# Two gated layers behind an attention: narrow v transfers issued by GpSimd, weights staged in idle buffers, and every engine's order laid anew

## The chip, the cores and the metric

One core of a Trainium2 chip runs the whole program. The metric is the time of one execution on the device in microseconds, the median over runs. The engines are TensorE (PE: matmuls and transposes), VectorE (DVE), ScalarE (ACT), GpSimd (POOL) and SyncE (SP). Each runs its own instructions in order; they meet through semaphores. In this kernel SyncE issues transfers and does nothing else, ScalarE issues a few at the start.

## The reference

```python
# attention: batch 2, 8 heads, 576 positions, 64 per head
q_d, k_d, v_d = means of 4 neighbouring positions of q, k, v
out_d = softmax(scale * q_d @ k_d.T) @ v_d            # 144 x 144
out_up = np.repeat(out_d, 4, axis=2)
mask = np.abs(pos[:, None] - pos[None, :]) < 4        # a band of 7
out_local = softmax(where(mask, scale * q @ k.T, -1e9)) @ v
x = (out_up + out_local)                              # as 1152 tokens x 512
# two gated layers, each w_in 512 x 2048 and w_out 2048 x 512
h = x @ w_in1
P = a[0] + a[1]*h + a[2]*h**2 + a[3]*h**3
Q = 1 + abs(b[0])*abs(h) + abs(b[1])*h**2
x = (P / (Q + 1e-6)) @ w_out1
h = x @ w_in2
out = (h * tanh(log1p(exp(h)))) @ w_out2
```

Inputs and output are float32.

## The kernel before

**Precision.** Each operand of the layers is held as a sum of two float16 parts, a head and a rest (`x_h`, `x_l`; `g_h`, `g_l`; the two parts of each weight). One product is three matmuls: head by head, head by rest, rest by head. The attention is computed in float32.

**Attention.** It is done in eight units m = 0 to 7: batch, half of the positions (288), and four heads (a "quad"). For a unit TensorE transposes q and k (`turn_q`, `turn_k`; three transposes each), makes the scores in the band (`score_local`) and of the means (`score_down`), transposes the probabilities (`turn_p`, `turn_d`) and multiplies by v (`out_local`, `out_down`). ACT empties banks and takes exponentials (`put_*`, `exp_*`), VectorE pools q and k, takes maxima, differences, sums and reciprocals and joins the two results (`join`). GpSimd pools v (`pool_v`: three additions, L1086 to L1090), multiplies the probabilities by the reciprocals (`norm_local` L1095, `norm_down` L1100) and makes the rest of x (`x_rest` L1107), after ACT made its head (`x_head` L769). For `out_local`, v lies in windows of 38 rows: 32 of its own and 3 from each neighbour (`load_windows`: two wide transfers, L446, and four narrow ones for the neighbours' rows, L448 to L451).

**Layers.** The tokens are cut in blocks: 256, 256, 256, 192, 192 in the first layer, 512, 384, 256 in the second. A tile q is one block and one or two columns of 128 of the 2048; there are 80, the first 40 in the first layer (8 to a block). `hidden` (L635) makes h of a tile, ACT and VectorE turn it into g (`first_reads`, `estimate`, `fraction`, `quotient`), ACT writes `g_h` (L822), GpSimd `g_l` (`rest`, L1123), and `output_first` (L658) or `output_second` (L681) adds the tile to y. TensorE runs hidden four tiles ahead of output (`LAG = 4`). A tile of block i needs `x_rest` of the units that its tokens come from.

**Weights.** Each layer's weights are 16 units of 128 x 1024 float32; an even unit is a piece of w_in, an odd one of w_out. SyncE loads a unit in a staging slot (`load_unit`, L466), ACT makes its head (`head_unit`, L777), and VectorE (`rest_unit`, L967) or GpSimd (L1113 and L1115) its rest. `SLOT` says which slot a unit uses; a slot is loaded again when the rest of its unit before is made. Slots 0 to 2 are buffers of their own (`raw`), 3 to 6 lie in `work`, which the tiles use later, and 7 to 9 in a region that attention uses until its end. Before the first tile ACT waits for the last unit of slots 3 to 6.

**Order.** What every engine does when is written out by hand in `PLACE`: for each engine and step a list of places, one for each unit. Places below 100 come before the tiles, in rising order; from 100 on they lie among the steps of the tiles (on GpSimd, place 100 + q is just before `rest(q)`; on TensorE two steps a tile, on VectorE six, on ACT three). `rest_unit` is with GpSimd where VectorE's list has `None`. SyncE goes through its whole list in order, and an issue that waits (for a buffer to be free) holds all that follow. `load_v(i)` from the third on waits for a `pool_v`, `load_q(m)` from the third on for transposes of `turn_q`.

## Time and profile before

| | |
|---|---|
| median of 3 runs | 496.24 us (493.97 to 498.06) |
| profiled execution: its own time | 494.09 us |
| its span, first to last instruction | 492.3 us |
| mean granted clock of TensorE | 0.989 |
| busy: PE, DVE, ACT, POOL | 453.2, 398.2, 301.8, 182.5 us |
| moved by DMA | 29.75 MB |

The profile is of one execution. A timeline's line says when a run of instructions started, how long it took, its source line and what it wrote and read, and in square brackets how long the engine stood idle before it and whose end released it. A stretch's line gives busy times by engine; the DMA share is the mean over the 16 DMA engines. The time outside the span (1.8 us here) belongs to the run's time.

### The profile page before, as it was taken

The page shows a single profiled execution, that of the slowest core. Times are in us where ns is not written, and L with a number is a line of the kernel's source. Part 1 is how long each engine was busy: PE and PEld are TensorE (multiplying, and loading weights), DVE is VectorE, ACT ScalarE, POOL GpSimd, SP SyncE. Part 2 cuts the span into 40 slices and gives each one's busy share as a digit, 9 for nine tenths or more (in the row PEclk, how much of TensorE's full clock was granted, in tenths as well). Part 3 has the DMA queues.
Part 4 walks back from the last instruction along what each step waited for, and adds up shares of the span by engine and source line. Part 5 has one row for each costly group of instructions (what it writes and reads, how often), then busy time and mean ns, then how long its engine had stood idle before and what let it go on. Part 6 is the DMA issues. An engine that isn't in the chain of part 4 may idle for free.

```text
span 492.3 us, 11376 instructions
## 1 busy us (share of the span) xinstructions
PE 453.2 (92%) x4496; PEld 330.5 (67%) x4496; DVE 398.2 (81%) x666; ACT 301.8 (61%) x545; POOL 182.5 (37%) x171
## 2 busy tenths in 40 slices
PE   4865788899999999898999999999999999999995
PEld 3654666788888888788988997444445555557662
DVE  3653969898899797999999877978778887878883
ACT  3533678587687667887879774544444555555542
POOL 4266484651333232865643222212122222222221
PEclk9999997899999999999999999999999999999999
DMA  8798697622000003341330000000000200000101
GB/s 183 154 142 244 191 199 175 162 69 70 1 3 2 3 2 104 114 127 45 106 110 1 1 2 2 0 2 0 1 0 3 85 1 0 1 2 1 65 1 43
DMA packets 45981, 29.75 MB, mean 60 GB/s; under 512 B 31336, under 2 KB 39528, under 8 KB 45928
## 3 DMA queue, kind: packets, MB, share of 16 engines
q1 hardware_dynamic: 44120, 28.58, 23.2%
q8 instruction: 36, 0.59, 0.5%
q10 hardware_dynamic: 1808, 0.44, 0.4%
q14 instruction: 17, 0.14, 0.1%
HBM read 26.65 MB, written 2.36 MB: 59 GB/s over the span
## 4 chain that ended last, share of the span: by engine, by line
PE 35%; issue 32%; POOL 12%; DVE 8%; SPq 6%; DMA 4%; ACT 3%; POOLq 0%; ACTq 0%; DVEq 0%
PE bank L635 13%; PE bank L658 12%; POOL g_l L1123 10%; DVE work L990 2%; PE bank L605 2%; DVE work L1028 2%; SPq L448 1%; DMA late<-in_k 1%; DMA late<-in_v 1%; PE bank L534 1%; DVE late L967 1%; PE bank L681 1%; DMA coef<-in_moe_b 1%; PE bank L502 1%; PE bank L561 1%
## 5 line engine op out<-in xcount | busy, mean ns | idle before, releaser
L1123 POOL TENSOR_TENSOR g_l<-work,g_h 128x512 f16<-128x512 f32 (+1 forms) x80 | 89.1, 1114 | 229.4 <-ACT g_h L822 211.2
L658 PE MATMUL bank<-g_h,w 128*128 128x256 f16 (+1 forms) x640 | 102.7, 264 | 7.3 <-POOL g_l L1123 6.0
L635 PE MATMUL bank<-x_h,w 128*128 128x256 f16 (+1 forms) x640 | 105.0, 268 | 1.0 <-DVE work L1004 1.0
L812 ACT ACTIVATE bank<-work,coef 128x512 f32<-128x512 f32 (+1 forms) x80 | 51.9, 649 | 75.0 <-DVE work L1000 66.1
L635 PE MATMUL bank<-x_h,late 128*128 128x512 f16 (+2 forms) x384 | 96.8, 326 | 0.0
L681 PE MATMUL bank<-late,g_h 128*128 128x512 f16 x288 | 92.1, 379 | 1.5 <-POOL g_l L1123 1.5
L635 PE MATMUL bank<-x_l,w 128*128 128x256 f16 (+1 forms) x320 | 85.6, 268 | 0.0
L658 PE MATMUL bank<-g_l,w 128*128 128x256 f16 (+1 forms) x320 | 84.5, 264 | 0.0
L658 PEld LDWEIGHTS bank<-g_h,w 128*128 128x128 f16 x640 | 61.3, 99 | 15.4 <-POOL g_l L1123 8.3
L635 PEld LDWEIGHTS bank<-x_h,w 128*128 128x128 f16 x640 | 62.3, 100 | 8.1 <-DVE work L1004 2.0
L635 PE MATMUL bank<-x_l,late 128*128 128x512 f16 (+2 forms) x192 | 62.6, 326 | 0.0
L635 PEld LDWEIGHTS bank<-x_h,late 128*128 128x128 f16 x384 | 37.6, 98 | 26.1
L681 PE MATMUL bank<-late,g_l 128*128 128x512 f16 x144 | 54.6, 379 | 0.0
L822 ACT ACTIVATE g_h<-work 128x512 f16<-128x512 f32 (+1 forms) x80 | 46.9, 586 | 8.5 <-DVE work L1028 6.3
L681 PEld LDWEIGHTS bank<-late,g_h 128*128 128x128 f16 x288 | 28.2, 98 | 34.9 <-POOL g_l L1123 2.5
L1018 DVE SCALAR_TENSOR_TENSOR work<-work,bank 128x512 f32<-128x512 f32 (+1 forms) x80 | 49.9, 624 | 0.0
L1022 DVE SCALAR_TENSOR_TENSOR work<-work,bank 128x512 f32<-128x512 f32 (+1 forms) x80 | 49.8, 623 | 0.0
L1000 DVE SCALAR_TENSOR_TENSOR work<-work 128x512 f32<-128x512 f32 (+1 forms) x40 | 47.9, 1197 | 0.0
L990 DVE SCALAR_TENSOR_TENSOR work<-work,coef 128x512 f32<-128x512 f32 (+1 forms) x40 | 39.1, 976 | 9.5 <-ACT work L798 9.4
L993 DVE TENSOR_SCALAR work<-work 128x512 f32<-128x512 f32 (+1 forms) x40 | 16.0, 400 | 35.0 <-ACT work L803 35.0
L706 ACT ACTIVATE late<-bank 128x288 f32<-128x288 f32 (+4 forms) x72 | 27.6, 414 | 22.2 <-PE bank L574 7.0
L1028 DVE SCALAR_TENSOR_TENSOR work<-work,coef 128x512 f32<-128x512 f32 (+1 forms) x40 | 38.0, 950 | 0.0
(99 smaller groups left out, 723.1 us busy)
## 6 DMA issues: line engine op xcount, KB each, us to landing
late<-in_v SPq DMA_DIRECT2D x16, 288.0 KB
raw<-in_moe_w_out SPq DMA_DIRECT2D x9, 512.0 KB, 6.0
raw<-in_moe_w_in SPq DMA_DIRECT2D x7, 512.0 KB, 5.6
late<-in_moe_w_in SPq DMA_DIRECT2D x7, 512.0 KB, 3.5
out<-w SPq DMA_DIRECT2D x9, 256.0 KB, 2.3
late<-in_k SPq DMA_DIRECT2D x15, 144.0 KB, 4.5
late<-in_moe_w_out SPq DMA_DIRECT2D x4, 512.0 KB, 3.8
late<-in_q SPq DMA_DIRECT2D x28, 72.0 KB, 2.7
```

Of the source, the lines that this page charges most:

```text
L635: last = pe.matmul(ps, w_in(l, wp)[:, kk, at], x[:, kk, t0:t0 + n], start=(kk == 0 and wp == 0 and x is x_h), stop=(kk == KD - 1 and wp == 1))
L658: last = pe.matmul(ps, w_out(0, wp)[:, f, 128 * d:128 * (d + 1)], g[q % 4][:, i * n:(i + 1) * n], start=(f == 0 and d % 2 == 0 and wp == 0 ...
L681: last = pe.matmul(y2_bank[row % 4][:, :], g[q % 4][:, i * n + 128 * t:i * n + 128 * (t + 1)], w_out(1, wp)[:, f, :], start=(f == 0 and wp ...
L706: act.activation(dst, src, ACT.Copy, scale=scale).then_inc(act_emptied, 1)
L812: act.activation(r, den[q % 3][:, 0:w], ACT.Ln, bias=(one_eps, two)[layer]).then_inc(ln_done, 1)
L822: act.activation(g_h[q % 4][:, 0:w], num[q % 4][:, 0:w], ACT.Copy).then_inc(g_head, 1)
L990: dve.scalar_tensor_tensor(out=d, in0=d, scalar=b1_abs, in1=ab[q % 2][:, 0:w], op0=ALU.mult, op1=ALU.add).then_inc(den_done, 1)
L1000: dve.scalar_tensor_tensor(out=d, in0=d, scalar=2.0, in1=d, op0=ALU.add, op1=ALU.mult).then_inc(den_done, 1)
L1018: dve.scalar_tensor_tensor(out=d, in0=d, scalar=(Q_ONE, 2.0)[layer], in1=r, op0=ALU.add, op1=ALU.mult).then_inc(nt_done, 1)
L1022: dve.scalar_tensor_tensor(out=d, in0=d, scalar=(2.0, 2.0 * K2)[layer], in1=r, op0=ALU.subtract, op1=ALU.mult).then_inc(nr_done, 1)
L1028: dve.scalar_tensor_tensor(out=t, in0=t, scalar=a_s[0], in1=d, op0=ALU.add, op1=ALU.mult).then_inc(g_done, 1)
L1123: pool.tensor_tensor(g_l[q % 4][:, 0:w], num[q % 4][:, 0:w], g_h[q % 4][:, 0:w], ALU.subtract).then_inc(g_rest, 1)
```

## The change

Four edits, and with them a new order of everything.

1. The four narrow transfers of each window move from SyncE to GpSimd, as a step `load_edges` in GpSimd's order with a semaphore of its own; the first two windows' come first of all, before any `pool_v`.
2. The coefficients a and b are loaded from ACT's queue at the start, no longer from SyncE amid the loads, and are computed first on ACT and VectorE.
3. Staging slots: 12 instead of 10. Slots 3 and 4 lie in the buffers of g, 5 and 6 in the second batch's half of `x_h` and `x_l` (pieces of w_in only), 10 and 11 in `work`, whose rows are dealt out anew. In place of ACT's one wait before the first tile, single waits stand before the step that first writes over a slot.
4. The first loads of q and k are shared by SyncE and ACT, half each.

```diff
 PLACE = {
...
-    ("dve", "rest_unit"): [1, None, 14, 51, None, 45, None, 42, 53, 49, None, None, 102.375, 103.25, 116.5, 138.5,
-        None, None, None, 210.5, 246.5, None, 228.5, 258.5, 270.5, None, 282.5, None, 264.5, 288.5, None, 216.5],
+    ("dve", "rest_unit"): [36, 33, 53, 39, None, 50, 28, None, 48, None, None, None, None, 120.75, None, 150.667,
+        222.333, 228.5, 324.5, 276.5, 288.5, 300.5, None, 252.5, 333.5, 222.667, 360.5, 312.5, 354.5, None, 342.5,
+        246.5],
...
-    ("pool", "norm_local"): [4, 8, 11, 14, 102.667, 107.333, 109.333, 113.5],
-    ("pool", "pool_v"): [1, 2, 5, 7, 19, 18, 102.333, 100.5],
-    ("pool", "rest_unit"): [None, 9, None, None, 0, None, 15, None, None, None, 16, 101.333, None, None, None,
-        None, 116.5, 117.5, 118.5, None, None, 121.5, None, None, None, 120.5, None, 123.5, None, None, 127.5,
...
+    ("pool", "load_edges"): [0, 1, 18, 103.25],
+    ("pool", "norm_down"): [4, 8, 11, 101.333, 105.5, 110.5, 113.333, 115.25],
+    ("pool", "norm_local"): [3, 7, 13, 15, 104.75, 109.333, 113.667, 115.5],
+    ("pool", "pool_v"): [5, 2, 9, 6, 17, 16, 104.25, 102.5],
+    ("pool", "rest_unit"): [None, None, None, None, 12, None, None, 19, None, 101.667, 21, 104.5, 100.5, None,
+        103.75, None, None, None, None, None, None, None, 121.5, None, None, None, None, None, None, 125.5, None,
         None],
-    ("pool", "x_rest"): [12, 13, 17, 101.667, 105.5, 109.667, 111.5, 115.5],
-    ("sp", "load_coefficients"): [28.9],
-    ("sp", "load_k"): [4.2, 5.7, 10.3, 15.0, 41.2, 44.4, 56.1, 60.8],
-    ("sp", "load_q"): [None, 1.0, 11.7, 30.9, 57.5, 54.6, 74.1, 91.5],
-    ("sp", "load_unit"): [2.5, 27.1, 13.2, 37.7, 8.6, 32.5, 39.5, 29.2, 36.0, 34.2, 42.6, 62.2, 45.8, 49.8, 59.0,
...
+    ("pool", "x_rest"): [10, 14, 20, 103.5, 109.667, 112.5, 115.75, 117.5],
+    ("sp", "load_k"): [1, 2, 3, 6, 22, 17, 32, 38],
+    ("sp", "load_q"): [0, 5, 11, 13, 27, 30, 42, 44],
+    ("sp", "load_unit"): [16, 15, 26, 18, 19, 23, 12, 25, 20, 29, 33, 31, 28, 37, 40, 45, 39, 43, 46, 48, 55, 49,
+        50, 52, 58, 47, 56, 53, 57, 54, 59, 51],
+    ("sp", "load_v"): [8, 4, 14, 10, 21, 24, 36, 34],
+    ("sp", "load_windows"): [9, 7, 35, 41],
 }
...
-SLOT = [4, 4, 5, 4, 1, 2, 2, 5, 1, 0, 0, 0, 1, 2, 2, 0, 8, 0, 8, 1, 7, 8, 0, 7, 7, 1, 7, 8, 8, 0, 8, 9]
+SLOT = [2, 0, 5, 4, 6, 1, 11, 2, 10, 0, 5, 1, 6, 2, 0, 1, 2, 0, 1, 8, 8, 9, 2, 0, 1, 7, 8, 2, 9, 0, 1, 7]
...
-        den = [work[:, i, :] for i in range(0, 3)]
-        num = [work[:, i, :] for i in range(3, 7)]
-        ab = [work[:, i, :] for i in range(7, 9)]
+        den = [work[:, i, :] for i in (0, 3, 6)]
+        num = [work[:, i, :] for i in (2, 5, 7, 8)]
+        ab = [work[:, i, :] for i in (1, 4)]
...
+        stage = ([plain(raw[:, i, :]) for i in range(3)] + [plain(g_spare[:, 1024 * i:1024 * (i + 1)]) for i in range(2)]
+                 + [[x[:, :, S:2 * S].bitcast(F32)[:, :, 0:256]] for x in (x_h, x_l)]
+                 + [plain(late[:, LATE + 1024 * i:LATE + 1024 * (i + 1)]) for i in range(3)]
+                 + [plain(spare[:, 512 * i:512 * i + 1024]) for i in (4, 6)])
...
+            def load_edges(n):
+
+                if n < 2:
+                    pool.wait_ge(guards, 8)
+                else:
+                    wait_local_out(pool, 2 + n % 2)
+
+                dst, src = windows(n)
+                T = 4 * U
+                pool.dma_start(dst[0:PAD, 1:T, :], src[QT - PAD:QT, 1:2 * T - 1:2, :]).then_inc(edge_loaded[n % 2], 16)
...
             dma_k(act, 0, range(1, 2))
-            dma_q(act, 0, range(4))
+            dma_q(act, 0, range(2, 4))
+            dma_k(act, 1, range(1, 2))
+            act.dma_start(a_raw, a.rearrange("(o n) -> o n", o=1).to_broadcast([128, 4])).then_inc(coef_loaded, 16)
+            act.dma_start(b_raw, b.rearrange("(o n) -> o n", o=1).to_broadcast([128, 2])).then_inc(coef_loaded, 16)
...
-                        for slot in range(3, 7):
-                            if in_slot[slot]:
-                                wait_rest(act, in_slot[slot][-1])
+                    if 1 <= m <= 2:
+                        wait_slot(act, 9 + m)
```

All other lists of `PLACE` change as well: three units of attention and the first two of `out_down` stay before the first hidden tile, now with `out_down(2)`, both `turn_p` of unit 2 and one more `turn_k`; the last `out_local` comes at TensorE's place 136.5 instead of 132.5, the last `join` of VectorE at 215.7 instead of 201.7. `head_unit` of the second layer stands on ACT at 158.5 to 219.5 instead of 153.5 to 192.5.

## Rows read from the trace of the kernel before

**Rows 1.** stretches of the span: length, busy us (instructions) by engine, PEclk, DMA share, GB/s.
```profile
0.00:57.60 57.60, 36.74 (x592) 28.88 (x593) 31.56 (x78) 25.32 (x47) 29.06 (x43) 1.00 0.79 176
57.60:92.80 35.20, 28.62 (x362) 22.93 (x359) 27.22 (x45) 25.59 (x47) 21.67 (x19) 0.90 0.90 203
92.80:193.00 100.20, 99.86 (x1449) 86.58 (x1450) 87.80 (x151) 70.58 (x134) 37.47 (x32) 0.99 0.10 24
193.00:262.00 69.00, 63.03 (x636) 56.38 (x635) 68.66 (x90) 57.70 (x98) 41.34 (x27) 1.00 0.35 108
```

**Rows 2.** timeline of TensorE: start, us, line, operation, idle before it.
```profile
10.80 1.19 PE L502 MATMUL bank<-ident,late 96*128 96x96 f32 x6 [2.83 <-DMA late<-in_k]
...
15.12 0.45 PE L529 MATMUL bank<-mask,ident_b 128*128 128x342 bf16 x1 [0.65 <-ACT late L706]
...
31.76 1.18 PE L574 MATMUL bank<-ident,late 72*72 72x72 f32 x8 [3.45 <-POOL late L1100]
...
57.40 0.42 PE L635 MATMUL bank<-x_h,w 128*128 128x256 f16 x1
...
83.23 0.27 PE L658 MATMUL bank<-g_h,w 128*128 128x256 f16 x1
...
92.80 0.39 PE L658 MATMUL bank<-g_h,w 128*128 128x256 f16 x1 [1.83 <-POOL g_l L1123]
```

**Rows 3.** timeline of SyncE's queue, first 45 us.
```profile
22.55 3.93 SPq L448 DMA_DIRECT2D late<-in_v  x1
...
28.07 0.52 SPq L451 DMA_DIRECT2D late<-in_v  x1
...
31.45 3.18 SPq L448 DMA_DIRECT2D late<-in_v  x1
...
36.12 0.63 SPq L451 DMA_DIRECT2D late<-in_v  x1
...
40.00 2.53 SPq L407 DMA_DIRECT2D late<-in_q  x4
```

**Rows 4.** timeline of GpSimd, 0 to 120 us.
```profile
7.41 0.10 POOL L1147 MEMSET mask<- 128x3 bf16 x1
...
26.01 0.72 POOL L1086 TENSOR_TENSOR late<-late 72x256 f32<-72x256 f32 x1 [6.81 <-DMA late<-in_v]
...
31.67 0.76 POOL L1095 TENSOR_TENSOR late<-late,small 128x342 f32<-128x342 f32 x1
...
80.14 1.15 POOL L1123 TENSOR_TENSOR g_l<-work,g_h 128x512 f16<-128x512 f32 x1 [1.29 <-ACT g_h L822]
...
116.78 1.16 POOL L1123 TENSOR_TENSOR g_l<-work,g_h 128x512 f16<-128x512 f32 x1 [3.38 <-ACT g_h L822]
```

**Rows 5.** one stretch of ten us, columns as in rows 1.
```profile
20.00:30.00 10.00, 6.24 (x163) 4.43 (x161) 7.66 (x16) 3.88 (x7) 3.68 (x6) 1.00 1.03 181
```

**Rows 6.** groups of instructions, line by form: busy us, mean ns.
```profile
L777 ACT ACTIVATE w<-raw 128x1024 f16<-128x1024 f32 x11 | 11.7, 1060 | 5.2 <-DMA raw<-in_moe_w_out 4.1 <-DMA raw<-in_moe_w_in 1.1
```

**Rows 7.** timeline of GpSimd in the change of layers.
```profile
225.56 1.05 POOL L1113 TENSOR_SCALAR late<-late 128x1024 f32<-128x1024 f32 x1
226.69 2.13 POOL L1115 TENSOR_TENSOR late<-late 128x1024 f16<-128x1024 f32 x1
```

**Rows 8.** stretches of the change of layers, columns as in rows 1.
```profile
197.94:240.54 42.60, 40.22 (x384) 35.75 (x385) 42.26 (x50) 35.30 (x58) 31.73 (x20) 1.00 0.31 91
240.54:264.05 23.51, 21.18 (x245) 19.61 (x243) 23.51 (x37) 19.55 (x36) 9.46 (x7) 1.00 0.27 85
264.05:291.83 27.78, 27.78 (x339) 27.67 (x337) 24.52 (x48) 21.52 (x46) 6.86 (x7) 1.00 0.01 2
```

**Rows 9.** timeline of VectorE in the change of layers.
```profile
216.37 0.74 DVE L1028 SCALAR_TENSOR_TENSOR work<-work,coef 128x512 f32<-128x512 f32 x1
217.03 1.22 DVE L967 SCALAR_TENSOR_TENSOR late<-raw,late 128x1024 f16<-128x1024 f32 x1
...
221.28 2.42 DVE L1028 SCALAR_TENSOR_TENSOR work<-work,coef 128x512 f32<-128x512 f32 x1
```

More of the change, by code:

```diff
@@ L277, in attention_moe_moe @@
         win_loaded = [sem(f"win_loaded{i}") for i in range(2)]
+        edge_loaded = [sem(f"edge_loaded{i}") for i in range(2)]
         coef_loaded = sem("coef_loaded")
-        w_loaded = [sem(f"w_loaded{i}") for i in range(10)]
+        w_loaded = [sem(f"w_loaded{i}") for i in range(12)]
         out_stored = sem("out_stored")
@@ L409, in dma_q, with windows @@
                               ).then_inc(q_loaded[m % 2], 16)
+        def windows(n):
+            quad = n % 2
+            dst = v_win[quad].rearrange("p h t d -> p (h t) d")
+            src = v[n // 2, 4 * quad:4 * quad + 4].rearrange("h (t r) d -> r (h t) d", r=QT)
+            return dst, src
         @block.sync
@@ L422, in load_q @@
                         wait_filled(sp, ("turn_q", 2 * (m - 2) + pair, 0))
-                dma_q(sp, m, range(4))
+                dma_q(sp, m, range(2 if m == 0 else 4))
             def load_v(i):
@@ L1147, in _ @@
             pool.memset(mask[1][:, U - 1, KW - PAD:KW], NEG).then_inc(masks, 1)
-            schedule = Schedule("pool", dict(pool_v=pool_v, norm_local=norm_local, norm_down=norm_down, x_rest=x_rest,
+            schedule = Schedule("pool", dict(load_edges=load_edges, pool_v=pool_v, norm_local=norm_local, norm_down=norm_down, x_rest=x_rest,
                                              rest_unit=rest_unit))
```

128 lines of the change are left out of this document (66 added, 62 removed), and 26 rows, old and new, of the table PLACE.

## The prediction

> **What bounds the kernel now.** I read the table of stretches first [rows 1]. From 92.8 to 193 us TensorE is busy in 99.86 of 100.20 us: there the kernel is a stream of matmuls, and only a shorter stream would help. The time to be had lies on both sides of it. In the first 57.6 us TensorE is busy in 36.74, in the next 35.2 in 28.62, and both stretches move the data hard (DMA share 0.79 and 0.90, 176 and 203 GB/s). In 193 to 262 it is VectorE that is full, 68.66 of 69.00.
>
> The timeline of TensorE then shows what it waits for early [rows 2]. The first transposes of k wait 2.83 us for their load, and the first local scores start at 15.12. At 31.76 it has stood 3.45 us for GpSimd's normalised probabilities. The first hidden tile begins at 57.40, the first output tile at 83.23; the second at 92.80, 1.83 us late, for GpSimd's g_l.
>
> The timeline of SyncE says why the loads are late [rows 3]. The four narrow transfers of a window hold its queue from 22.55 to 28.59 us and again from 31.45 to 36.75: 11.3 us for eight, 1.42 each on average, 0.52 and 3.93 at the ends of the eight. Everything issued after them is that much later, q for units 2 and 3 (40.00) among it.
>
> The timeline of GpSimd shows the other half [rows 4]: done with masks at 7.5, it stands 6.81 us before 26.01 for v, and so ends the first norm_local only at 32.4.
>
> **The change, part by part.** *Narrow transfers and new order at the start.* SyncE loses eight issues before 57 us (11.3 us) and GpSimd gains them, in front of pool_v and the norms. No row shows GpSimd issuing a transfer, so I bound one by SyncE's own, 0.52 to 3.93 us, and take their mean, 1.42. Eight end at 7.5 + 11.3 = 18.8 us; v is by then loaded (its first load moves to fifth in SyncE's order, ahead of all weights). pool_v takes three additions of 0.72, norm_local 0.76 [rows 4]: the first norm_local ends near 22 instead of 32.4. Queued behind the transfers are all of GpSimd's steps, and TensorE waits for those; and SyncE's third load of v waits for the first pool_v, so that q for unit 2 goes out near 21. With GpSimd at 3.93 each, norm_local would end at 42; the gain is gone at about 2.7.
>
> *Weights later, q, k and v sooner, through more slots.* Before, two weight units stand among the first k loads; now none stands before the thirteenth place. q(0) and k(0) to k(2), 1.2 MB, take 6.5 us at 181 GB/s [rows 5] and land near 8; their last transposes (1.19 for two groups, [rows 2]) let the local scores start near 11.4, and the k wait of 2.83 us goes. That is hidden by the wait for GpSimd. What then ends last is not a chain of attention but the data. I count bytes (from the shapes: a weight unit 0.524 MB, each load of q, k or v 0.295, a window 0.59 and its edges 0.109). GpSimd's order puts rest_unit(10) ahead of its first g_l, so the first output tile needs weight unit 10, which stands 34th in SyncE's order. Up to v(2): q, k and v four times each, two windows, unit 6: 5.46 MB, nearly all in runs of 256 bytes. The stretch 20 to 30 us moved such data at 181 GB/s with the DMA engines full [rows 5]: 30.2 us. From there to unit 10: twelve units, three k, two v, two q, 8.35 MB. The stretch from 57.6 to 92.8 us has that mix, 203 GB/s at a share of 0.90, so 225 if the engines are kept full: 37.1 us. Does SyncE keep them full? Its own issues up to there add to some 35 us (2.53 for a load of q [rows 3], less for the others), and by my walk through the waits for slots it stays 1 to 2 MB ahead, so yes. Start 0.7 us: unit 10 lands at 68.0. Behind it follow head_unit 1.06 [rows 6], GpSimd's conversion 1.05 + 2.13 [rows 7], g_l 1.15 [rows 4], and 0.4 of handing over: the first output tile at 73.8 instead of 83.23. **Term A: -9.4.** Attention does not end later: the last that x_rest(1) waits for is unit 4 (7.85 MB, landing near 42), which ACT and GpSimd convert ahead of it (1.06, 3.2, then norm_local and x_rest, 2), so hidden(0) comes near 50; hidden(1) waits for unit 2, 27th in the order, until about 57; that tile, hidden(2), hidden(3) and the attention between them take some 12 more, to 69. Ends of A: no rate brings the output before 70, -13; at 176 GB/s throughout (the stretch before 57.6) unit 10 lands at 79.2 and the tile starts at 85, +1.8.
>
> *GpSimd's row after that.* From g_l(0) to g_l(5) the new order gives GpSimd four conversions (12.7), two pool_v (4.5), one window's four transfers (5.7), five g_l (5.8) and three attention steps (one at 0.76, two of 576 columns scaled to 1.3): 32.1 us. Before, these five tiles took 80.14 to 116.78, 36.6 us [rows 4]. It fits, and the 1.83 us stall at 92.80 has no cause any more, as the load of v that it came from is no longer last. **Term B: -1.8**, from 0 to -4.5.
>
> *Conversions of the second layer.* Seven of these sixteen were GpSimd's, now two. In 197.94 to 240.54 us eight tiles run in 42.60; by their matmuls (seven tiles of twice 192 columns take 27.78 in the last of [rows 8], 1.98 a half; a half of 256 columns, by their ratio, 2.64; here are twelve of these and four of the others) it should be 39.6. From 240.54 five tiles take 23.51 instead of 19.8. So 6.7 us go in the change of layers, with VectorE at 42.26 of 42.60 and 23.51 of 23.51. What makes VectorE full is its own conversions of 1.22 and GpSimd's: while these run, L1028 takes 2.42 instead of 0.74 [rows 9], 1.68 more, and they hold GpSimd 3.2 before its next g_l. A conversion moved to VectorE costs it 1.14 (with overlap) and frees it of 1.7. The new row also spreads them: fourteen on VectorE from tile 21 to tile 44, in place of nine from 19 to 32 with seven of GpSimd's from 16 to 27. A tile of 192 columns leaves VectorE 27.78 - 24.52 = 3.26 over seven tiles, 0.47 each [rows 8]; eight conversions in sixteen such tiles do not quite fit, so I keep 2.5 us of loss. **Term C: -4.2**, from 0 to -6.7.
>
> *Left to do later.* At the first output tile the new order has three groups of k transposes and two of probabilities still to do that were done before, and two of q done that were not: three groups more, some 0.4 us each at the higher clock level, **term D, +1.2**, as TensorE is full from there.
>
> *At nothing:* slots laid in g's and x's buffers (by the order their last unit is converted before the first step that writes there; the new waits stand ahead of ACT's reads of tiles 1 and 2 and would cost what unit 8 or 6 is late, but both load before unit 2), and coefficients first (two small issues on ACT's queue; ACT can empty no bank before they land, which the 11.4 holds and GpSimd's wait hides).
>
> **The sum.** -9.4 - 1.8 - 4.2 + 1.2 = -14.2. The profiled run took 494.09 (span 492.3 and 1.8 around it), which gives 479.9; the median shown, 496.24, lies 2.1 above that run, so I predict 482. All terms at their ends give 473 or 499; two of the three at an end, 474 to 489.
>
> **A rule beside it.** The eight transfers took 11.3 us of SyncE [rows 3]. The Trainium skill's page "DMA: Bandwidth & Descriptors", section "Issuing engines are not separate DMA queues", says that starting transfers from several engines saves only the sequencer's time to start them, which is usually small, since all run on the same DMA engines. Here the issue time is not small by the row; but the 0.79 and 0.90 of [rows 1] agree with its other half. The same page's "Specifications" give about 1 us to the first byte of a transfer from GpSimd; eight at that price would end at 15.5 and move A by nothing, as data bound it.
>
> **Rivals.** *Data come no faster* (chance 0.17). The bytes are the same and the engines are nearly full already. For it: 0.79 and 0.90. Against it: the first stretch is not full, and its bytes stood behind the issues of [rows 3]. At 176 GB/s A is +1.8, and with B, C and D the time is 496.2 - 3.0 = 493; at 203 for the second part unit 10 lands at 72, A is -5.4, the time 486. I put it at 490.
>
> *GpSimd becomes the bound between the first tiles* (0.15). The 32.1 us are at undisturbed rows; 1.3 times as long, as when VectorE crowds it, they are 41.7, 5 more than before. Then -9.4 + 5 - 4.2 + 1.2 = -7.4: 489.
>
> *Slower: the transfers are dear on GpSimd* (0.15). If one costs 3.93, as the dearest on SyncE, GpSimd is free at 39 us, norm_local(0) ends 10 later than before, hidden(0) comes at 67 and the first output 9 later than 83.23; the four transfers between the first tiles bring 42 us for 36.6, +5.4; C takes 4.2 off, D adds 1.2: +11, 508. It decides from 2.7 us a transfer. For it: one row of 3.93 and one of 3.18. Against it: the other six share 4.2 us, and the long ones came straight after wide window loads, when the queue was full.
>
> **Chances.** Forecast 0.53, the rivals 0.17, 0.15, 0.15. A measurement here tells about 1% from no change, so 491.3 is the border. Forecast nearly all below (0.51), GpSimd's bound mostly (0.11), the data half (0.08): faster 0.70; same 0.15; slower 0.15. The range that leaves out the dear transfers and a little at the bottom is 473 to 494.
>
> **What would show it.** Right: narrow transfers on GpSimd's queue near 1.4 us each, norm_local(0) ending before 25, DMA share over 0.9 up to 60 us, the first output tile between 70 and 77, five tiles of 192 columns in 20 to 21 us where 23.51 stood. Wrong: a GpSimd free only after 25, unit 10 landing after 75, or TensorE waiting for g_l at tiles 1 to 5.

## The result, and the profile after

The changed kernel takes 489.4 us (median of four runs, 488.07 to 491.6) against 496.5 of the kernel before on the same chip: ratio 0.9875, 95% interval 0.9833 to 0.9917. It is faster by 1.25%, half of what was forecast (482.0), and inside the range. A median leaves out executions that took over 1.5% more than the fastest of their kernel. The profiled execution took 488.07 us (span 486.2), 6.0 less than the one before.

The stretches of the changed kernel, cut at its first hidden tile (59.82), its second output tile (90.26) and then as in [rows 1]; the columns are those of [rows 1]:

```profile
0.00:59.82 59.82, 38.92 (x614) 30.27 (x615) 32.45 (x81) 25.00 (x50) 33.07 (x51) 0.64 1.06 204
59.82:90.26 30.44, 23.75 (x243) 19.39 (x241) 22.79 (x33) 22.22 (x36) 24.97 (x22) 0.86 0.64 117
90.26:193.00 102.74, 100.50 (x1470) 87.65 (x1469) 86.62 (x156) 73.35 (x138) 50.38 (x43) 1.00 0.20 43
193.00:262.00 69.00, 67.97 (x788) 63.68 (x786) 62.35 (x102) 59.60 (x107) 23.38 (x20) 1.00 0.25 77
```

The first stretch is 2.2 us longer, not seven shorter, although it now moves 204 GB/s instead of 176. The last one is where the gain lies: TensorE is busy in 67.97 of 69 us where it was 63.03, and VectorE is no longer full.

TensorE's timeline answers to [rows 2]:

```profile
11.36 0.44 PE L535 MATMUL bank<-mask,ident_b 128*128 128x342 bf16 x1
...
27.77 1.23 PE L592 MATMUL bank<-late 72*64 72x72 f32 x16 [3.74 <-POOL late L1103]
31.80 1.22 PE L520 MATMUL bank<-ident,late 96*128 96x96 f32 x6 [2.81 <-DMA late<-in_q]
...
54.09 1.07 PE L580 MATMUL bank<-ident,late 72*72 72x72 f32 x7 [5.05 <-issue]
...
59.82 0.42 PE L642 MATMUL bank<-x_h,w 128*128 128x256 f16 x1
...
74.52 0.28 PE L642 MATMUL bank<-x_h,w 128*128 128x256 f16 x1 [3.56 <-DVE work L1017]
...
82.55 1.19 PE L520 MATMUL bank<-ident,late 96*128 96x96 f32 x6 [3.13 <-DVE late L932]
83.54 3.77 PE L665 MATMUL bank<-g_all,w 128*128 128x256 f16 x24
...
90.26 2.78 PE L665 MATMUL bank<-g_all,w 128*128 128x256 f16 x24
```

The local scores start at 11.36 instead of 15.12, but the first output tile at 83.54, where it was 83.23. On the way TensorE waits 3.74 us for GpSimd's pooled v, 2.81 for q, 5.05 before 54.09 for nothing that the profile shows ("issue"; more of it below), 3.56 for VectorE, and 3.13 more at 82.55 for a bank: the two turns of q (`turn_q` 11 and 8) that stand in its order just ahead of the tile need a bank that VectorE empties late. The tile itself takes 3.77 us, the next one 2.78.

SyncE's queue (start, duration, line), for [rows 3]:

```profile
9.89 3.52 SPq L463 DMA_DIRECT2D late<-in_v  x2
13.45 2.40 SPq L451 DMA_DIRECT2D late<-in_v  x1
15.90 5.29 SPq L463 DMA_DIRECT2D late<-in_v  x2
21.23 3.64 SPq L451 DMA_DIRECT2D late<-in_v  x1
24.97 2.53 SPq L420 DMA_DIRECT2D late<-in_q  x4
...
32.70 0.57 SPq L451 DMA_DIRECT2D late<-in_v  x1
```

The narrow issues are gone, yet two wide window loads (L463) hold the queue 3.52 and 5.29 us and two loads of v 2.40 and 3.64. What held SyncE before seems to have been less the narrow transfers' own cost than wide loads ahead of them that had not moved yet; it is now held at what follows.

GpSimd's timeline, for [rows 4], and the stretch 10 to 20 us, for [rows 5]:

```profile
7.65 0.91 POOL L1114 DMA_DIRECT2D late<-in_v  x1
...
12.67 0.69 POOL L1117 DMA_DIRECT2D late<-in_v  x1
...
17.32 0.76 POOL L1122 TENSOR_TENSOR late<-late,small 128x342 f32<-128x342 f32 x1 [1.59 <-DVE small L946]
...
25.35 0.72 POOL L1099 TENSOR_TENSOR late<-late 72x256 f32<-72x256 f32 x1 [5.05 <-DMA late<-in_v]
...
36.49 0.72 POOL L1099 TENSOR_TENSOR late<-late 72x256 f32<-72x256 f32 x1 [1.99 <-DMA late<-in_v]
...
77.66 1.79 POOL L1154 TENSOR_TENSOR g_all<-work,g_all 128x512 f16<-128x512 f32 x1 [1.29 <-ACT g_all L833]
```

```profile
10.00:20.00 10.00, 6.60 (x158) 5.08 (x160) 8.10 (x16) 4.17 (x12) 7.17 (x10) 0.86 1.36 111
```

A narrow transfer costs GpSimd 0.68 to 0.91 us, eight end at 13.36, and the first `norm_local` at 18.1 instead of 32.4. But then GpSimd waits 5.05, 2.68 and 1.99 us for three loads of v: while the narrow transfers run, the DMA engines move only 111 GB/s at a share of 1.36. (The share adds up the times of all packets; above 1, several are under way on one engine at once.)

The change of layers, for [rows 8]: eight tiles from the 17th output tile, then five:

```profile
196.36:237.96 41.60, 40.94 (x460) 37.13 (x457) 37.14 (x58) 37.09 (x62) 13.78 (x11) 1.00 0.33 102
237.96:257.76 19.80, 19.80 (x243) 19.80 (x241) 18.45 (x33) 16.50 (x32) 8.22 (x7) 1.00 0.09 28
```

The five tiles take 19.80 us instead of 23.51, TensorE without a gap. So the 6.1 us of the span come thus: to the first output tile +0.3, from there to the 17th -1.9 (1.3 of it because the last `out_local` is now done after it), to the 30th -4.7, the rest +0.2.

### The profile page after: what moved, and what is told of

It reads as the page before. It is cut to its first block, busy times and chain, and to the rows that moved or that the text cites. A ratio compares the mean times of both kernels' runs of the same rounds, so it can differ in the third digit from the quotient of the medians.

```text
span 486.2 us, 11381 instructions
## 1 busy us (share of the span) xinstructions
PE 449.9 (93%) x4496; PEld 330.7 (68%) x4496; DVE 388.5 (80%) x669; ACT 300.8 (62%) x545; POOL 183.3 (38%) x181
## 3 DMA queue, kind: packets, MB, share of 16 engines
q1 hardware_dynamic: 42096, 28.14, 25.0%
## 4 chain that ended last, share of the span: by engine, by line
PE 44%; issue 33%; POOL 11%; DMA 4%; SPq 4%; DVE 2%; ACT 2%; POOLq 0%; ACTq 0%; DVEq 0%
PE bank L642 18%; PE bank L665 18%; POOL g_all L1154 10%; DMA late<-in_v 2%; SPq L463 2%; PE bank L612 2%; DMA g_all<-in_moe_w_out 1%; PE bank L540 1%; PE bank L688 1%; DMA late<-in_k 1%; PE bank L592 1%; PE bank L580 1%; DVE work L1041 1%; PE bank L520 1%; ACT late L713 1%
## 5 line engine op out<-in xcount | busy, mean ns | idle before, releaser
L1154 POOL TENSOR_TENSOR g_all<-work,g_all 128x512 f16<-128x512 f32 (+1 forms) x80 | 88.6, 1108 | 250.5 <-ACT g_all L833 214.8
L665 PE MATMUL bank<-g_all,w 128*128 128x256 f16 (+1 forms) x960 | 102.2, 263 | 0.7 <-POOL g_all L1154 0.7
L688 PE MATMUL bank<-late,g_all 128*128 128x512 f16 x432 | 99.6, 379 | 1.6 <-POOL g_all L1154 1.5
L665 PEld LDWEIGHTS bank<-g_all,w 128*128 128x128 f16 x960 | 88.0, 98 | 9.1 <-POOL g_all L1154 0.9
L688 PEld LDWEIGHTS bank<-late,g_all 128*128 128x128 f16 x432 | 42.0, 98 | 49.8 <-POOL g_all L1154 2.5
L833 ACT ACTIVATE g_all<-work 128x512 f16<-128x512 f32 (+1 forms) x80 | 47.0, 587 | 4.7 <-DVE work L1041 2.5
L1003 DVE SCALAR_TENSOR_TENSOR work<-work,coef 128x512 f32<-128x512 f32 (+1 forms) x40 | 32.3, 806 | 16.2 <-ACT work L807 16.2
L1006 DVE TENSOR_SCALAR work<-work 128x512 f32<-128x512 f32 (+1 forms) x40 | 17.9, 448 | 29.3 <-ACT work L812 29.2
L804 ACT ACTIVATE work<-bank 128x512 f32<-128x512 f32 (+1 forms) x40 | 22.1, 553 | 30.6 <-PE bank L642 30.0
L812 ACT ACTIVATE work<-bank 128x512 f32<-128x512 f32 (+1 forms) x40 | 22.2, 555 | 19.7 <-PE bank L642 19.6
L642 PEld LDWEIGHTS bank<-x_l,w 128*128 128x128 f16 x320 | 31.7, 99 | 2.4
```

The lines of the kernel that those rows point to most:

```text
L642: last = pe.matmul(ps, w_in(l, wp)[:, kk, at], x[:, kk, t0:t0 + n], start=(kk == 0 and wp == 0 and x is x_h), stop=(kk == KD - 1 and wp == 1))
L665: last = pe.matmul(ps, w_out(0, wp)[:, f, 128 * d:128 * (d + 1)], g[q % 4][:, i * n:(i + 1) * n], start=(f == 0 and d % 2 == 0 and wp == 0 ...
L688: last = pe.matmul(y2_bank[row % 4][:, :], g[q % 4][:, i * n + 128 * t:i * n + 128 * (t + 1)], w_out(1, wp)[:, f, :], start=(f == 0 and wp ...
L812: act.activation(d, ps, ACT.Exp, scale=1.0 / HS).then_inc(h_read, 1)
L833: act.activation(g_h[q % 4][:, 0:w], num[q % 4][:, 0:w], ACT.Copy).then_inc(g_head, 1)
L1003: dve.scalar_tensor_tensor(out=d, in0=d, scalar=b1_abs, in1=ab[q % 2][:, 0:w], op0=ALU.mult, op1=ALU.add).then_inc(den_done, 1)
```

## The experiments

Fifteen kernels. Each median stands with its ratio to the kernel before and the 95% interval; starts of tiles and waits are of one profiled execution each.

Such starts scatter from one execution to the next. Six of the kernels are the same program up to the first hidden tile, which came at 56.8 to 59.9; four are the same up to the first output tile, which came at 81.2 to 85.9; three up to the fifth, at 114.9 to 120.3 (the changed kernel's own 59.82, 83.54 and 114.87 are among them). A start inside these ranges tells nothing of an edit; the medians decide. From the fifth output tile to the end the changed kernel and ten of the eleven kernels that edit it ahead of that tile took 371.3 to 371.7 us, so whatever such an edit gains must show in that tile.

### Who moves the narrow transfers, and when

**On SyncE again.** In the changed kernel, `load_edges` is gone from GpSimd's order and its four issues stand behind the two wide ones:

```diff
-    ("pool", "load_edges"): [0, 1, 18, 103.25],
...
                     sp.dma_start(dst[at + PAD:at + PAD + QT, :, :], ...).then_inc(win_loaded[n % 2], 16)
+                sp.dma_start(dst[0:PAD, 1:T, :], ...).then_inc(edge_loaded[n % 2], 16)
...
```

> The changed kernel (489.4), but the sixteen narrow transfers are issued by SyncE again, right behind the two wide ones of their window. Theory 1 (it is the traffic of the narrow transfers that slows all transfers, whoever issues them): the stretch 10 to 20 us moves about as little as in the changed kernel (111 GB/s, up to 130), the first output tile starts within 2 us of 83.5, and the time is 487 to 492. Rival (a transfer issued by GpSimd is what slows the others): the stretch rises above 150 GB/s, the first output tile starts before 81, the time is 483 to 487. Second rival (taking them off SyncE is what the change gained in the prologue): the tile starts after 86 and the time is 493 to 497.

Measured: 489.75 (0.9877, 0.9813 to 0.994). The stretch 10 to 20 us moves 154 GB/s at a share of 1.11, as the first rival had it, and the first hidden tile starts at 55.6. But the first output tile starts at 82.0 (the bank holds it for 4.46 us), and the time is that of theory 1: who issues the narrow transfers changes the stretch and not the time.

**None.** The changed kernel without `load_edges` and without the wait for it; VectorE sets the windows to zero first.

> The changed kernel without any narrow transfer: the rows of the neighbouring windows are left at zero, set by VectorE before its first work, so the work of all engines stays the same but for GpSimd's 16 issues and the traffic (this leaves out the neighbours' rows of v). Theory 1 (traffic of the narrow transfers): the stretch 10 to 20 us rises from 111 GB/s to over 150, the waits of the pooling of v on GpSimd (5.05, 2.68, 1.99) shrink to less than half, the first output tile starts before 80, and the time is 481 to 486. Rival (the order of the transfers and their bytes, not the narrow ones): the stretch stays under 130 GB/s, the tile starts at 82 to 84, the time is 487 to 490.

Measured: 485.39 (0.98, 0.9736 to 0.9863); 176 GB/s in 10 to 20 us, the first hidden tile at 50.41, the first output tile at 75.80. Theory 1, but for one of the waits for v: 5.05 and 2.68 became 1.63 and 1.33, 1.99 became 2.40. The queues of the two profiles (packets, MB, the packets' time as share of 16 engines' span) show what the narrow transfers do to the others. Of the changed kernel:

```profile
q1 hardware_dynamic: 42096, 28.14, 25.0%
q0 software_dynamic: 1024, 0.47, 1.1%
```

and without them:

```profile
q1 hardware_dynamic: 42096, 28.14, 22.8%
```

The same 42096 packets of the same bytes took 25.0% of 486.2, 121.6 us, instead of 22.8% of 482.8, 110.1; the narrow ones' own 1.1% is 5.3 us. Over all runs, by the same product: 120.8 to 125.8 us in the eight versions of the changed kernel in which GpSimd issues them, 110.1 to 115.9 in the three without any, and 111.8 to 115.9 in the three in which SyncE issues them, their own time included there. So with 0.47 MB issued by GpSimd the packets of the other transfers took 5 to 16 us longer in sum; with the same rows issued by SyncE less than 6, their own included. This is time under way and not time lost, as packets overlap.

**In the kernel before.** Only this edit: four issues moved from `load_windows` to GpSimd.

```diff
+    ("pool", "load_edges"): [-2, -1, 17.5, 101.8],
```

> The kernel before (496.5) with this one part of the change: the narrow transfers issued by GpSimd, the first eight ahead of all its other scheduled work, the others each behind the sum of the last window that used the buffer. Theory 1 (the narrow transfers cost the same traffic wherever they are issued, and the path to the first output tile has another end): the first output tile within 1.5 us of 83.2, the time 494 to 498. Rival (SyncE's issues were the prologue's bound, as the prediction had it): v's windows complete 5 us or more earlier, the first output tile starts before 80, and the time is 488 to 493.

Measured: 493.15 over ten runs (0.9943, 0.9899 to 0.9987), between the two forecasts; the first output tile at 82.3 as theory 1 had it, `pool_v` of v 0 at 29.04 instead of 26.01. By itself this edit is worth 0.6% (0.1 to 1.0). Where, its profile can't show: that execution, 495.86, is the slowest of the ten.

**Later on GpSimd.**

```diff
-    ("pool", "load_edges"): [0, 1, 18, 103.25],
+    ("pool", "load_edges"): [4.2, 6.5, 101.1, 103.25],
```

> The changed kernel with GpSimd issuing the narrow transfers later: the first four behind the first two normalisations (near 19 us instead of 7.65), the next four behind the pooling of v 3, the third four behind the second remainder instead of ahead of the first. Theory 1 (their traffic, in the time when v and q are landing, delays both): the stretch 10 to 20 us moves 140 to 180 GB/s instead of 111, the first hidden tile starts at 53 to 57 instead of 59.8 (50.4 without any), the first output tile at 79 to 82, and 0 to 3 us of that reach the end: 486.5 to 489.5. Rival (they cost the same whenever they run, as the transfers behind them are late by as much): the first hidden tile at 58.5 or later, the time 488.5 to 491.

Measured: 490.4 (0.9874, 0.9813 to 0.9935). The stretch moved 170 GB/s and the first hidden tile came at 56.5, as theory 1 said; the first output tile at 83.4 and the time did not follow. Of the 3 to 4 us by which the first hidden tile is earlier here or with SyncE, nothing reaches the end.

### What holds the first tiles

**The turns of q behind the first tile.**

```diff
-    ("pe", "turn_q"): [..., 103.75, 109.5, 110.857, 103.5, ...],
+    ("pe", "turn_q"): [..., 104.4, 109.5, 110.857, 104.2, ...],
```

> The changed kernel with two turns of q (numbers 11 and 8) placed behind the first output tile on TensorE, so that the tile does not wait with them for a bank that VectorE empties. Theory (these two held the tile for the 3.1 us between the end of GpSimd's remainder at 79.45 and its start at 83.54... from 82.55 on the turns themselves): the first output tile starts at 79.5 to 80.5, and 1.5 to 3.5 us of it reach the end: 486 to 488. Rival (the next tiles wait for the same VectorE work anyway): the first tile starts near 80 but the second and third are where they were, 90.3 and 97.1, and the time is within 1 of 489.4.

Measured: 489.21 (0.9864, 0.9801 to 0.9927), the rival. TensorE's timeline of this kernel shows the wait moved, not gone:

```profile
81.91 2.79 PE L665 MATMUL bank<-g_all,w 128*128 128x256 f16 x24 [1.32 <-POOL g_all L1154]
86.64 0.69 PE L520 MATMUL bank<-ident,late 96*128 96x96 f32 x6 [1.93 <-DVE late L932]
```

The tile starts when GpSimd has its g_l; then the same turns wait 1.93 us for the same VectorE step, and the second tile starts at 90.5, where it was.

**Four pieces behind the eighth hidden tile.** Places 110.429, 110.571, 110.714 and 110.857 on TensorE became 111.1 to 111.4.

> The changed kernel with the last two turns of k of the second batch's first heads (15 and 10), the local scores 4 and the turn of q 10 placed behind the eighth hidden tile on TensorE instead of ahead of it. Theory (between the fourth and the fifth output tile TensorE waits 1.07 and 1.18 us for ScalarE to empty the two banks that these turns share, and this is where an earlier first tile is given back): the waits fall on time in which the tile's own chain runs; the fifth output tile starts 1 to 2.5 us earlier than 114.9 and the time is 487 to 488.5. Rival (GpSimd's remainder of the fifth tile, ready at 110.7, and VectorE's order behind these scores are as late): the fifth tile within 0.7 us of 114.9, the time 489 to 491.

Measured: 493.62 (0.9942, 0.99 to 0.9985); the fifth tile starts at 122.2, in an execution of 497.71. Neither theory nor rival: it is some 4 us worse, though its interval just overlaps that of the changed kernel. With the later narrow transfers:

> Both of the two changes last named together: the narrow transfers later, and four of TensorE's attention pieces behind the eighth hidden tile. Theory (an earlier first tile is given back between the fourth and the fifth tile, and what these pieces wait for is why): the fifth output tile starts at 109 to 112 instead of 114.9, and the time is 483 to 487, below both alone. Rival (VectorE's and ScalarE's own work between the first and the fifth tile sets it): the fifth tile starts at 113 or later, the time within 1 us of the better one of the two alone.

Measured: 493.28 over ten runs (0.9953, 0.9912 to 0.9994), the fifth tile at 119.3. VectorE's timeline of this one says why:

```profile
108.90 0.68 DVE L1035 SCALAR_TENSOR_TENSOR work<-work,bank 128x512 f32<-128x512 f32 x1
115.37 1.41 DVE L894 TENSOR_REDUCE late<-late 128x144 f32<-128x576 f32 x2 [5.80 <-ACT late L713]
116.70 0.74 DVE L1017 SCALAR_TENSOR_TENSOR work<-work,coef,bank 128x512 f32<-128x512 f32 x1
```

VectorE's order has the pooling of those turns (L894) inside a tile's chain. It stood 5.80 us for ScalarE to empty their banks, and the tile's next step (L1017) stood behind it, and behind that the differences that TensorE waits for at 118.67, just ahead of the fifth tile. A piece moved on one engine has to be moved on all.

### The clock behind the waits

In the kernel without narrow transfers the first output tile is 7.7 us early and the end only 4.0. Its TensorE timeline shows where the rest goes:

```profile
74.81 1.19 PE L519 MATMUL bank<-ident,late 96*128 96x96 f32 x6 [4.46 <-DVE late L930]
75.80 4.56 PE L663 MATMUL bank<-g_all,w 128*128 128x256 f16 x24
...
103.86 0.44 PE L534 MATMUL bank<-mask,ident_b 128*128 128x342 bf16 x1 [1.80 <-ACT late L711]
...
111.42 2.79 PE L663 MATMUL bank<-g_all,w 128*128 128x256 f16 x24
```

The tile at 75.80 takes 4.56 us, the one at 111.42 takes 2.79. After a wait of 4.46, and again after waits of 1.06 and 1.80 behind the fourth tile, the granted clock of the next 4 us reads 0.57 and 0.50 (0.50 is the lower level, 1.2 GHz; 1.00 is 2.4 GHz), and the hidden tile at 106.06 takes 4.8 instead of 2.8. The fourth to the fifth output tile take 14.4 us; in the changed kernel 10.9.

**Idle matmuls in the waits.** Matmuls whose results nobody reads, into a bank that is free, ahead of the fourth hidden tile, ahead of the turns of q, and on both sides of the last turns of k. The entries are bank, number of matmuls, and how many tiles' h must have been read first:

```diff
+    ("pe", "fill"): [102.9, 103.4, 110.3, 110.6],
...
-FILL = []
+FILL = [(5, 26, 0), (5, 30, 0), (1, 8, 6), (1, 10, 6)]
```

> The changed kernel with idle matmuls (results unused, banks that are free then) where TensorE waits longest between the first hidden tile and the fifth output tile: 26 ahead of the fourth hidden tile, 30 ahead of the two turns of q that hold the first output tile, 8 and 10 on the two sides of the turns of k between the fourth and the fifth output tile. Theory (what an earlier first tile gains is given back because TensorE, after these waits, runs its next tiles at the lower clock: the first output tile took 3.77 us, the later ones 2.79): the fifth output tile starts 1 to 3 us earlier than in the same kernel without (114.9 to 117.8 in the profiles so far), the granted clock stays at 0.9 or more from 76 to 112 us, and the median falls by 1 to 3 us, to 486.5 to 488.5. Rival (the waits for VectorE and ScalarE themselves are the bound, and a slow tile hides in the next wait): the median within 0.8 us of 489.4.

Measured: 487.65 (0.9851, 0.9803 to 0.9898), the fifth tile at 112.6: the theory in its numbers, though the interval overlaps that of the changed kernel. By the ratios the gain is 1.2 us, by the medians 1.75. The stretch 68 to 112 us of the changed kernel, and then of this one:

```profile
68.00:112.00 44.00, 35.06 (x433) 29.68 (x431) 35.16 (x51) 31.69 (x58) 35.73 (x28) 0.92 0.57 97
```

```profile
68.00:112.00 44.00, 41.95 (x522) 36.07 (x519) 37.80 (x53) 31.64 (x58) 36.79 (x30) 1.00 0.63 104
```

The clock is 1.00 instead of 0.92.

**Two of the four groups, without narrow transfers.** `FILL = [(1, 8, 6), (1, 10, 6)]` at 110.3 and 110.6.

> The kernel without the narrow transfers (it leaves out the neighbours' rows of v, and took 485.4) with the last two groups of idle matmuls alone, 8 and 10 on the two sides of the turns of k between the fourth and the fifth output tile. Theory (its eighth hidden tile took 4.7 us at the lower clock instead of 2.7, behind waits of 1.06 and 1.80, and this ate 2.8 of the 7.7 us by which its first output tile was early): from the fourth to the fifth output tile 11 to 12 us instead of 14.4, and 482 to 483.5 in all. Rival (the waits are the bound): 14 us or more again, and 484.8 to 486.

Measured: 484.94 (0.9797, 0.9749 to 0.9845). The gap was cured, 11.5 us instead of 14.4, but the time is the rival's: in this profile the first output tile came at 78.9, behind a bank wait of 5.15 and at the lower clock, and the fifth at 111.42, as without the idle matmuls. Up to the fourth tile the two kernels are the same program, so the 3.1 us between their first tiles are scatter.

**All four, narrow transfers on SyncE.**

> The changed kernel with the narrow transfers issued by SyncE again (489.75 so) and the four groups of idle matmuls. Theory of the clock: the lead of its first hidden tile (55.6 against 59.8) is kept better, 485.5 to 488. Rival: 489 to 490.5.

Measured: 485.32 (0.9792, 0.9747 to 0.9837), just under the theory's lower end. This kernel leaves nothing out and is 2.1% under the kernel before and some 4 us under the changed one (the two intervals just touch). Why is less clear: its profile, of the slowest of its six executions (486.95), has the first hidden tile at 57.7, within the scatter, so that a kept lead is not shown; the fifth tile comes at 113.6.

**All four, without narrow transfers.**

> The kernel without the narrow transfers (it leaves out the neighbours' rows of v) with all four groups of idle matmuls. Theory (the missing part of the forecast gain has two causes, the narrow transfers' traffic and the tiles that run at the lower clock behind the waits that an earlier start brings): neither is there, so the first output tile starts at 74 to 77, the fifth at 105 to 109, and the time is 479 to 483, which is the forecast of 482 that left both out. Rival (a third cause between the first and the fifth tile, VectorE's and ScalarE's order, holds the fifth tile at 110 or later): the time is 484 to 486, as with either alone.

Measured: 483.13 (0.9717, 0.9679 to 0.9755); first hidden tile 53.7, first output tile 78.7, fifth 109.7. Every number lies a little on the wrong side of the theory's border (77, 109, 483.0) and none on the rival's. With both causes out the kernel is 1.1 us from the forecast; how far that is luck is said below.

**The second window later.** The version with the narrow transfers on SyncE and all four groups (485.32), with `load_windows` at [9, 12.5, 35, 41] instead of [9, 7, 35, 41] on SyncE.

> The kernel with the narrow transfers on SyncE and the four groups of idle matmuls (485.3), and the loads of the second window, with its narrow transfers, moved in SyncE's order from ahead of v 0 to behind weight unit 6. Theory of the order (what stands ahead of v and q is what delays the prologue, whichever queue issues it): the pooling of v 0 starts before 20 instead of 22.9, the first hidden tile at 51 to 55 instead of 55.6 to 57.7, the time 482 to 485. Rival (the engines are full to 60 us anyway, and the first hidden tile waits for the sum of the bytes): the first hidden tile at 55.5 or later, the time within 1 of 485.3.

Measured: 486.18 (0.9787, 0.9755 to 0.9819), first hidden tile 57.95: the rival. The pooling of v 0 starts at 20.5 (21.2 without this edit), that of v 2 at 35.9 (35.0): the order only changed which load came late.

### The change of layers

**Five conversions back to GpSimd.** `rest_unit` 16, 25, 17, 31 and 23 at 119.5, 119.7, 121.7, 123.5 and 124.5 on GpSimd.

> The changed kernel with five of the second layer's conversions (weight units 16, 17, 23, 25 and 31) given back from VectorE to GpSimd, at about the same tiles. Theory (the gain of 4.7 us from the 17th to the 30th output tile comes from where the second layer's conversions run: VectorE's own operations stretch while GpSimd converts, as 0.74 to 2.42 in the trace before): the stretch from the 17th to the 30th output tile grows from 61.4 to 64 to 67 us, and the time to 492 to 496. Rival (the gain comes from when the conversions are due, not from the engine): the stretch stays within 1 us of 61.4 and the time within 1.5 of 489.4.

Measured: 515.12 (1.0341, 1.0263 to 1.042), far beyond both, and no test of either. ScalarE's timeline shows another mechanism:

```profile
229.46 1.06 ACT L786 ACTIVATE late<-late 128x1024 f16<-128x1024 f32 x1 [8.31 <-DMA late<-in_moe_w_out]
...
246.56 1.06 ACT L786 ACTIVATE late<-raw 128x1024 f16<-128x1024 f32 x1 [6.59 <-DMA raw<-in_moe_w_out]
```

GpSimd came to these conversions later than VectorE (unit 25 was begun 20.3 us after the 17th output tile instead of 13.3), so their staging slots came free later, SyncE's next loads stood behind them, and ScalarE, in order, stood for those.

**The same question in the kernel before.** Five of GpSimd's conversions to VectorE:

```diff
-    ("dve", "rest_unit"): [..., None, None, None, 210.5, 246.5, None, 228.5, 258.5, 270.5, None, ...],
+    ("dve", "rest_unit"): [..., 210.7, 216.3, 222.5, 210.5, 246.5, 240.5, 228.5, 258.5, 270.5, 234.5, ...],
```

> The kernel before (496.3) with five of the second layer's conversions that GpSimd does (weight units 16, 17, 18, 21, 25) given to VectorE, at about the same tiles, staging slots as they are. Theory 1 (the gain of the layer change is that GpSimd converts less, so that VectorE's own operations stretch less: about 1.7 us a conversion saved for 1.2 spent): the stretch from the 17th to the 30th output tile shrinks from 66.1 by 1 to 4 us, the time is 492 to 495.5. Theory 2 (the gain is that fewer conversions fall into this stretch at all, because more staging places let them be spread): VectorE, full there, takes five times 1.2 us more, the stretch grows by 1 to 6 us, the time is 497 to 502.

Measured: 498.34 (1.0015, 0.9971 to 1.0059): theory 2.

**Four conversions earlier in the changed kernel.** `rest_unit` 18, 19, 21 and 27 on VectorE from 324.5, 276.5, 300.5 and 312.5 to 228.7, 258.5, 246.7 and 252.7.

> The changed kernel (489.4) with four of VectorE's conversions of the second layer (weight units 18, 19, 21 and 27) done some 15 to 80 us earlier, between the 21st and the 28th output tile, as dense as in the kernel before; slots, engine and all else as they are. Theory 2 (the layer change was gained because fewer conversions fall into the stretch where VectorE is full): the stretch from the 17th to the 30th output tile grows from 61.4 by 2 to 5 us, the time is 491.5 to 494.5. Theory 1 (it was gained because GpSimd converts less): the stretch within 1 us of 61.4, the time within 1.2 of 489.4.

Measured: 495.89 over twelve runs (0.9982, 0.9948 to 1.0015): theory 2 again, by more than it said; the gain of the whole change is gone. The 13 tiles from the 17th to the 30th output tile, in the changed kernel, then in this one, then in the one with five conversions moved in the kernel before:

```profile
196.36:257.76 61.40, 60.74 (x700) 56.93 (x697) 55.59 (x90) 53.59 (x94) 22.00 (x18) 1.00 0.25 78
```

```profile
196.30:262.30 66.00, 61.70 (x700) 56.66 (x697) 60.81 (x93) 53.69 (x94) 23.06 (x18) 1.00 0.23 73
```

```profile
202.30:269.50 67.20, 61.44 (x625) 55.12 (x626) 67.15 (x91) 55.29 (x93) 23.04 (x17) 1.00 0.28 88
```

Eight conversions fall into this stretch of the changed kernel, eleven and fourteen into the other two, and fourteen into the same stretch before (seven of them on GpSimd), which took 66.1. Seven on GpSimd or two, fourteen take 66 to 67 us: the engine hardly counts. That the number does is shown by eight against eleven alone. It is not the only thing, as eleven take as long as fourteen, with VectorE busy in 60.81 of 66.00 us and not full; where they stand may count as well, and no run separates the two.

## Why the prediction was right or wrong

**The step that failed is in term A**: "What then ends last is not a chain of attention but the data", and with it the 5.8 us from there to the tile: "unit 10 lands at 68.0 [...] the first output tile at 73.8 instead of 83.23". -9.4 was forecast, +0.3 came. Followed along the prediction's own path, the 9.7 us between 73.8 and 83.54 are these:

- *The data*, 1.7. Unit 10 was issued at 62.87 and landed 6.9 us later, at 69.7. "The stretch 20 to 30 us moved such data at 181 GB/s [...]: 30.2 us." The rate was taken from a stretch without narrow transfers by GpSimd. They were priced as time on GpSimd, and that part was even too dear (1.42 against 0.7); what they do to the other transfers was priced at nothing. v 2 was there at 36.5 instead of 30.9. Without them v 2 is there at 31.8, the first hidden tile starts at 50.4, where "near 50" stood, and unit 10 lands at 63.7.
- *ScalarE*, 1.7. It does its list in order, was at the tiles from 67.9 on, and made the head of unit 10 at 71.39.
- *The chain behind the head*, 2.3: 8.1 us instead of 5.8, as GpSimd has the rest of x of a third attention unit in front of that conversion, and its g_l, stretched to 1.79, waits 1.29 for ScalarE.
- *The bank*, 4.1. From g_l at 79.45 to the tile at 83.54 is time that the prediction did not have: the two turns of q ahead of the tile. Moving them alone gains nothing, as the next tiles wait for the same step of VectorE.

So eight of the 9.7 us are not data. In the thirteen kernels of the changed order that keep these turns ahead of the tile, it starts 11.6 to 15.5 us after unit 10 landed, also where that was at 63.7; in the one with the turns behind it 6.0, near the 5.8. What ended last was VectorE's work on the first tiles. The chain that ended last in the changed kernel, followed back by the profile (start, duration, what), has no transfer between 42.4 us and the tile:

```profile
49.05 5.05 issue
...
74.39 2.53 DVE work L1041
...
77.32 0.45 DVE late L932
...
80.81 0.74 DVE work L1041
...
81.95 0.47 DVE late L932
...
82.55 1.19 PE bank L520 x6
```

At 74.39 a step of VectorE takes 2.53 us beside GpSimd's conversion (74.25 to 76.38); the same step takes 0.74 at 80.81.

**A wait nobody priced.** The 5.05 us at the head of that chain have no releaser in the profile, but the trace has a hint. The profile's queue q8, named "instruction", moves 36 packets of 16 KB. One of them runs from 51.29 to 52.53:

```profile
q8 instruction: 1, 0.02, 5.6%
```

(the DMA queues between 51.2 and 52.6 us; between 49 and 51.2 there is none), and TensorE goes on at 54.09. In all seventeen kernels such a packet ends 1.3 to 1.6 us before TensorE goes on at this place, inside the same transposes of probabilities. So it seems to have stood for its own instructions. The three kernels of the old order stood 0.20 to 0.65 us there, the fourteen of the changed order 1.75 to 5.05, with and without narrow transfers. Why more, and what it is worth at the end, no run tests.

Even an early first tile would not have been worth its lead: the prediction carried the lead to the end unchanged. Between the first and the fifth output tile TensorE waits for banks that ScalarE and VectorE empty, and behind these waits runs its tiles at the lower clock. From 489.4, idle matmuls give 1.75, the narrow transfers back on SyncE 2.3 more, and none of them another 2.2: 483.1 for a forecast of 482. By the ratios to the kernel before, each taken on the chip of its runs, the three steps are 1.2, 2.9 and 3.7. Neighbouring steps of this row overlap in their intervals; its ends do not.

That the row ends so near the forecast is in part luck. The profiled execution of its last kernel is 11.1 us shorter than the one before, where -14.2 was summed, and by other terms: to the first output tile -4.5, to the fifth +0.1, to the 17th -2.4 (1.3 of it the last `out_local`, as above), to the 30th -4.7, the rest +0.4.

**Term B** (-1.8) did not come: from the first to the fifth tile 31.3 us for 30.9, and 30.4 with the idle matmuls. The wait at the second tile is gone, as said, but new ones of 1.07 and 1.18 stand behind the fourth. **Term C** (-4.2) came, -4.7, by half of its reasons. "The new row also spreads them" was right; that a conversion moved to VectorE "costs it 1.14 (with overlap) and frees it of 1.7" is not borne out by moving five. **Term D** (+1.2) can't be seen apart from B. Local scores at 11.36 (11.4 was forecast) were right, and five tiles in 19.80 us ("20 to 21") nearly.

None of the prediction's own signs of being wrong came: GpSimd was free at 13.4, unit 10 landed before 75, and TensorE did not wait for g_l at the first tiles. What failed, VectorE's part ahead of the first tile, had no sign and no price.

**The rivals.** "Data come no faster", put at 490 with a chance of 0.17, is what happened in its effect, with another cause than its own: the rate rose from 176 to 204 GB/s up to the first hidden tile, and came too late for v. GpSimd was not the bound between the first tiles: TensorE waits there for ScalarE and VectorE, not for g_l. The dear transfers, the rival on the slower side, are refuted by 0.68 to 0.91 us.

**The rule beside it.** The Trainium skill's page "DMA: Bandwidth & Descriptors", section "Issuing engines are not separate DMA queues", says that all issuers share the same DMA engines, so that another issuer saves only issue time. The runs agree: 489.4 us with one issuer, 489.75 with the other. They go further in one stretch, where the same transfers moved at 111 to 122 GB/s with GpSimd's issues and at 153 to 159 with SyncE's. The same page's "Latency and other measured facts" offers, as an uncertain guess at why DMA engines 7 and 15 are usually the slower ones, that the rings which hold GpSimd's descriptors lie behind ports that also serve these two; no run here shows whether that is what happened.

**Open.** By what mechanism transfers issued by GpSimd slow the others, why TensorE's wait before 54.09 is longer in the changed order, and why the narrow transfers on SyncE gain nothing without idle matmuls and seem to gain with them.

## What to carry to other kernels

Price a transfer that moves to another queue twice: as time on its issuer (0.7 us each here), and as what the transfers beside it lose (in the stretch where eight of them ran, 111 GB/s where 176 moved without them). When a forecast says that data end last, add up each engine's own list up to the same point, banks included: here VectorE ended later. Before counting a lead at the first tile, look for the next place where the engine waits for others, and count what it runs at the lower clock behind that wait; filling the wait with idle matmuls is cheap to try. Work that can be done any time belongs out of the stretch in which its engine is full, whichever engine does it.

## What the runs showed of the hardware

- With narrow transfers from GpSimd under way, the engines moved 111 to 122 GB/s at a share of 1.34 to 1.37 in 10 to 20 us, in the six kernels of the changed order that issue them there first; 153 to 186 GB/s at 1.05 to 1.32 in the eight that do not. In the old order the stretch was not slower for it: 143 GB/s at 1.18 with GpSimd's issues, 138 at 0.66 in the kernel before, whose narrow transfers come later.
- TensorE stood up to 5.05 us with no releaser in the profile, and in all seventeen traces went on 1.3 to 1.6 us after a packet of the queue "instruction" had ended.
- The granted clock's column is not a speed in the prologue: six transposes took 1.19 us where it reads 1.00 [rows 1, 2], and 1.22 at 31.80 where it reads 0.50; at 106.59, at 1.00, six of another turn took 0.66.
